# Two-step groups for the attention work inside an expert loop

**Trace summary.** How to read it: one execution, slowest core, us unless ns; L and a number is a source line. 1 busy time by engine, 2 the same in 40 slices (tenths; PEclk the granted TensorE clock), 3 DMA queues, 4 the chain that set the end, 5 groups by cost and what they waited for, 6 DMA issues and landing times.

```text
span 974.6 us, 18507 instructions
## 1 busy us (share of the span) xinstructions
PE 947.3 (97%) x6059; PEld 786.2 (81%) x6059; DVE 562.6 (58%) x1102; ACT 457.2 (47%) x996; POOL 638.6 (66%) x572
## 2 busy tenths in 40 slices
PE   8899999999999999999999999999999999999995
PEld 5587888888888888888888888888898988897532
DVE  6765555555565675565555555766565555555602
ACT  6754544554454574544444444544344434432312
POOL 5877667667678897666666677897857666651000
PEclk9999999999999999999999999999999999999998
DMA  9822232332232332332232221237212212137896
GB/s 285 255 69 69 91 98 79 90 102 74 90 109 69 91 106 73 91 108 69 90 115 61 90 86 44 67 96 278 82 61 68 71 58 86 44 132 277 347 391 235
DMA packets 86419, 116.90 MB, mean 120 GB/s; under 512 B 6224, under 2 KB 56912, under 8 KB 86368
## 3 DMA queue, kind: packets, MB, share of 16 engines
q1 hardware_dynamic: 84752, 109.89, 34.7%
q0 software_dynamic: 1616, 6.36, 1.7%
HBM read 111.51 MB, written 4.72 MB: 119 GB/s over the span
## 4 chain that ended last, share of the span: by engine, by line
PE 81%; POOL 9%; issue 3%; DVE 2%; ACT 1%; DVEq 0%; POOLq 0%; ACTq 0%
PE banks L1483 37%; PE banks L1464 31%; PE banks L1407 2%; PE banks L1357 2%; POOL xt L736 2%; POOL h_lo L726 2%; PE banks L1647 2%; PE banks L1620 1%; POOL ws_lo L706 1%; PE banks L1381 1%; POOL w_lo L706 1%; POOL xT_lo L742 1%; PE banks L1383 1%; PE banks L1545 1%; POOL pr L675 1%
## 5 line engine op out<-in xcount | busy, mean ns | idle before, releaser
L1168 DVE SCALAR_TENSOR_TENSOR acc<-banks,prob,acc 128x512 f32<-128x512 f32 x288 | 215.8, 749 | 193.6 <-PE banks L1483 193.4
L1483 PE MATMUL banks<-w_hi,h_hi 128*128 128x512 f32 x576 | 226.3, 393 | 2.7 <-POOL h_lo L726 1.7
L1483 PE MATMUL banks<-w_hi,h_lo 128*128 128x512 f32 x576 | 228.2, 396 | 0.0
L1483 PE MATMUL banks<-w_lo,h_hi 128*128 128x512 f32 x576 | 227.4, 395 | 0.0
L726 POOL TENSOR_TENSOR h_lo<-c,h_hi 128x384 fp32r<-128x384 f32 x141 | 146.2, 1053 | 117.6 <-ACT c L926 117.6
L924 ACT ACTIVATE h_hi<-c 128x384 fp32r<-128x384 f32 x141 | 73.2, 519 | 148.7 <-PE banks L1483 94.5
L706 POOL TENSOR_TENSOR ws_lo<-w_sum,ws_hi 128x1024 fp32r<-128x1024 f32 x47 | 114.4, 2435 | 41.6 <-ACT ws_hi L900 41.3
L1464 PE MATMUL banks<-xT_hi,ws_hi 128*128 128x384 f32 x376 | 128.5, 342 | 2.5 <-POOL ws_lo L706 1.8
L1483 PEld LDWEIGHTS banks<-w_hi,h_lo 128*128 128x128 f32 x576 | 107.9, 187 | 23.1
L1464 PE MATMUL banks<-xT_lo,ws_hi 128*128 128x384 f32 x376 | 126.4, 336 | 0.0
L1464 PE MATMUL banks<-xT_hi,ws_lo 128*128 128x384 f32 x376 | 126.1, 335 | 0.0
(11 more groups left out here) (190 smaller groups left out, 1583.4 us busy)
## 6 DMA issues: line engine op xcount, KB each, us to landing
w_raw<-w SPq DMA_DIRECT2D x96, 512.0 KB, 4.2
slot_w<-m2w SPq DMA_DIRECT2D x4, 2048.0 KB, 11.6
slot_early<-m2w POOLq DMA_DIRECT2D x3, 2048.0 KB, 12.4
slot_early<-m2w SPq DMA_DIRECT2D x3, 2048.0 KB, 12.1
v_a<-v_n SPq DMA_DIRECT2D x20, 256.0 KB, 5.4
v_b<-v_n SPq DMA_DIRECT2D x20, 256.0 KB, 5.5
q_a<-q_t SPq DMA_DIRECT2D x10, 288.0 KB, 4.7
k_a<-k_t SPq DMA_DIRECT2D x10, 288.0 KB, 5.6
```

The lines of the kernel that those rows point to most:

```text
L1168: dve.scalar_tensor_tensor(acc[:, tile, :], ps_y[tt % 2][:, :], prob[:, tile, bass.ds(e, 1)], acc[:, tile, :], ALU.mult, ALU.add).then_inc ...
L1483: ins = pe.matmul(ps_y[tt % 2][:, :], hh[:, f, tt * P:(tt + 1) * P], wp[u % 2][:, f, :], start=m == 0, stop=m == 3 * FT - 1)
```

**Old kernel.**

| | before |
|---|---|
| median of 3 runs | 975.59 us (974.69 to 977.96) |
| the profiled execution, its own time | 976.42 us |
| its span in the trace | 974.6 us |
| PE busy | 947.3 us (97%) |
| PE weight loads busy | 786.2 us (81%) |
| POOL busy | 638.6 us (66%) |
| DVE busy | 562.6 us (58%) |
| ACT busy | 457.2 us (47%) |
| chain of waits that ended last | PE 81%, POOL 9%, issue 3%, DVE 2% |
| mean granted PE clock | 0.995 |

**Reference program.**

```python
scores = np.matmul(q, k.transpose(0, 1, 3, 2)) / np.sqrt(64)
rel = pos[:, None] - pos[None, :]
mask = (rel >= 0) & (rel < 128)
scores = np.where(mask, scores - slopes[:, None, None] * np.abs(rel)[None, :, :], -1000000000.0)
attn = np.exp(scores - np.max(scores, axis=-1, keepdims=True))
attn = attn / (np.sum(attn, axis=-1, keepdims=True) + 1e-09)
x = np.matmul(attn, v)                 # (4, 8, 576, 64), then 2304 tokens x 512
p = probs / (probs.sum(-1, keepdims=True) + 1e-09)
for e in range(4):                     # w1[e]: 512 x 1024, w2[e]: 1024 x 512
    out += p[:, e:e + 1] * (np.maximum(x @ w1[e], 0.0) @ w2[e])
```

**Change tried.** In the body the attention steps go in pairs. `ATTEND_AT` and `SCORE_AT` name three places in an expert (pieces 0 or the end, 17, 35); at each, the V products of the two earlier steps run one after the other, and the scores of the next two steps follow. The transposes stay single, at six places. Both steps' scores share banks 3 and 4 side by side, the second half of the transposes goes to bank 5, and so a step's copy of the transposed weights is two instructions. The V products of a pair go to one 256-column piece of bank 5, copied to SBUF once a pair (three copies for six steps, where there were two). The bias of a pair of heads is made once instead of twice, `w2_rest` stands one piece earlier, and the steps of the third pass are in another order. The lead has 28 steps, so that 44 are left for the body. The waits of GpSimd and ScalarE on `s_oc` count copied steps now instead of copies.

```diff
     PLAN = [[((0, 0), (0, 1)), ((0, 2), (0, 3)), ((0, 4), (0, 5)), ((0, 6), (0, 7)), ((0, 8), (1, 2)), ((1, 0), (1, 1))],
             [((0, 3), (0, 4)), ((0, 5), (0, 6)), ((0, 7), (0, 8)), ((1, 0), (1, 1)), ((1, 2), (1, 3)), ((1, 4), (1, 5))],
-            [((0, 6), (0, 7)), ((0, 8), (1, 2)), ((1, 0), (1, 1)), ((1, 3), (1, 4)), ((1, 5), (1, 6)), ((1, 7), (1, 8))]]
+            [((0, 6), (0, 7)), ((1, 0), (1, 1)), ((0, 8), (1, 2)), ((1, 5), (1, 8)), ((1, 3), (1, 4)), ((1, 6), (1, 7))]]
     LAST_A = [max(a for a in range(ATT) if any(w == 0 for w, _ in plan[a])) for plan in PLAN]
     FIRST_B = [min(a for a in range(ATT) if any(w == 1 for w, _ in plan[a])) for plan in PLAN]
     HEADS = [0, 2, 1, 3]
     OUT_STEPS = 4
     STEPS = KD * ATT
-    LEAD = STEPS + 3
+    LEAD = STEPS + OUT_STEPS
...
-        SCORE_BANKS = ([3], [6, 0])
-        OUT_BANKS = ([5], [5, 4])
+            return n if (v + 9) % ATT == 0 and 0 < n <= KD else None
+
+        def bias_buf(n, lead):
+
+            return n % 2 if lead else 0
+
+        def pair_place(n, a):
+
+            return place(n, a - a % 2)
+
+
+
+        LEAD_SCORES = (6, 0)
+        LEAD_OUT = (5, 4)
+        PAIR_OUT = bank[5][:, 0:2 * WIN]
...
         def score_banks(a, lead):
-            sets = SCORE_BANKS[lead]
-            return banks[:, sets[a % len(sets)]:sets[a % len(sets)] + 2, 0:BAND]
+            if lead:
+                return banks[:, LEAD_SCORES[a % 2]:LEAD_SCORES[a % 2] + 2, 0:BAND]
+            return banks[:, 3:5, BAND * (a % 2):BAND * (a % 2) + BAND]
 
         def transposed(a, lead):
+
             if lead:
-                return bank[2 + a % 2].rearrange("p (h k q) -> p h k q", h=2, k=2)
-            return banks[:, 3:5, 2 * WIN:4 * WIN].rearrange("p h (k q) -> p h k q", k=2)
+                both = bank[2 + a % 2].rearrange("p (h k q) -> p h k q", h=2, k=2)
+                return both[:, :, 0, :], both[0:QS, :, 1, :]
+            return banks[:, 3:5, 2 * BAND:2 * BAND + WIN], bank[5][0:QS, 2 * WIN:4 * WIN].rearrange("p (h q) -> p h q", h=2)
+
+        def pair_tokens(p, n, a):
+
+            x = x_raw(p).rearrange("p (i c t) -> p i c t", i=KD, c=4)
+            i = bass.ds(head(p, n), 1)
+            if p == 1:
+                return x_raw(p)[:, bass.ds(head(p, n) * NP + 2 * WIN * (a // 2), 2 * WIN)], PAIR_OUT
+            out_ = PAIR_OUT.unsqueeze(1)
+            if a // 2 == 1:
+                return x[:, i, :, WIN:BAND], out_.rearrange("p o (c t) -> p o c t", c=4)
+            return x[:, i, a // 2:a // 2 + 2, 0:WIN], out_.rearrange("p o (c t) -> p o c t", c=2)
...
-        BODY_S = [0, 9, 17, 26, 35, 43]
+        SCORE_AT = [0, 0, 17, 17, 35, 35]
+        MASK_AT = [0, 1, 17, 18, 35, 36]
+        EXP_AT = [1, 2, 18, 19, 36, 37]
+        INV_AT = [2, 3, 19, 20, 37, 38]
+        NORM_AT = [3, 5, 20, 22, 38, 40]
+        TRANS_AT = [8, 12, 25, 29, 43, 47]
         BODY_END = NQ * len(PIECES)
-        BODY_T = [t + 7 for t in BODY_S]
-        BODY_A = BODY_S[1:] + [BODY_END]
+        ATTEND_AT = [17, 17, 35, 35, BODY_END, BODY_END]
+        OUT_AT = [18, 18, 36, 36, BODY_END, BODY_END]
+        COMB_AT = (3, 19)
...
-            if p + 1 == PASSES or t not in at:
+            if p + 1 == PASSES:
                 return []
-            m = at.index(t)
-            a = (3 + m) % ATT
-            n = KD * (p + 1) + e + m // 3
-            ap = p + 1 + (1 if last and m >= 3 else 0)
-            return [(ap, n, a)] if ap < PASSES else []
+            steps = [(p + 1 + (last and m >= 2), KD * (p + 1) + e + (m >= 2), (OUT_STEPS + m) % ATT)
+                     for m in range(ATT) if at[m] == t]
+            return [s_ for s_ in steps if s_[0] < PASSES]
...
             def pT_copy(p, n, a, lead):
                 act.wait_ge(s_tp, FROM + place(n, a) + 1)
                 act.wait_ge(s_pv, FROM + place(n, a) - 1)
-                m = 1 if is_first(p, a) else 2
-                act.activation(pT[a % 2][:, :, 0:m, :], transposed(a, lead)[:, :, 0:m, :],
-                               ACT.Copy).then_inc(s_ta, 1)
-
-            def out_copy(p, n, a, lead):
+                front, rest = transposed(a, lead)
+                ins = act.activation(pT[a % 2][:, :, 0, :], front, ACT.Copy)
+                if not is_first(p, a):
+                    ins = act.activation(pT[a % 2][0:QS, :, 1, :], rest, ACT.Copy)
+                ins.then_inc(s_ta, 1)
...
+            def pair_copy(p, n, a):
+                act.wait_ge(s_pv, FROM + place(n, a) + 1)
+                act.nop(nofuse=True)
+                act.activation(*pair_tokens(p, n, a), ACT.Copy).then_inc(s_oc, 2)
...
-                dve.wait_ge(s_sc, FROM + place(n, a) + 1)
+                dve.wait_ge(s_sc, FROM + (place(n, a) + 1 if lead else pair_place(n, a) + 2))
                 dve.wait_ge(s_exp, FROM + place(n, a) - 1)
-                dve.wait_ge(s_bias, bias_no(n, a, lead))
+                dve.wait_ge(s_bias, n + 1)
...
-                dve.tensor_copy(pT[a % 2][:, :, 0:m, :], transposed(a, lead)[:, :, 0:m, :]).then_inc(s_td, 1)
+                if lead:
+                    both = bank[2 + a % 2].rearrange("p (h k q) -> p h k q", h=2, k=2)
+                    dve.tensor_copy(pT[a % 2][:, :, 0:m, :], both[:, :, 0:m, :]).then_inc(s_td, 1)
+                    return
+                front, rest = transposed(a, lead)
+                ins = dve.tensor_copy(pT[a % 2][:, :, 0, :], front)
+                if m == 2:
+                    ins = dve.tensor_copy(pT[a % 2][0:QS, :, 1, :], rest)
+                ins.then_inc(s_td, 1)
...
-                        if up is not None and k == 11:
+                        if up is not None and k == 10:
...
-                pe.wait_ge(s_neg, FROM + place(n, a) - len(SCORE_BANKS[lead]) + 1)
+                pe.wait_ge(s_neg, FROM + (place(n, a) - 1 if lead else pair_place(n, a)))
...
             def transposes(p, n, a, lead):
                 pe.wait_ge(s_norm, FROM + place(n, a) + 1)
                 copied(n, a - (2 if lead else 1), lead)
-                dst, buf = transposed(a, lead), pr_of(n, a, lead)
+                if not lead and a % 2 == 0:
+                    pe.wait_ge(s_neg, FROM + place(n, a) + 2)
+                    pe.wait_ge(s_oc, FROM + place(n, a))
+                (front, rest), buf = transposed(a, lead), pr_of(n, a, lead)
                 for h in range(2):
-                    ins = pe.transpose(dst[:, h, 0, :], buf[:, h, 0:P], ident[:, :])
+                    ins = pe.transpose(front[:, h, :], buf[:, h, 0:P], ident[:, :])
                     if not is_first(p, a):
-                        ins = pe.transpose(dst[0:QS, h, 1, :], buf[:, h, P:BAND], ident[:, :])
+                        ins = pe.transpose(rest[:, h, :], buf[:, h, P:BAND], ident[:, :])
                 ins.then_inc(s_tp, 1)
...
             def attend(p, n, a, lead):
-                ps_o = out_bank(n, a, lead)
+                ps_o = out_bank(n, a) if lead else PAIR_OUT
                 copied(n, a, lead)
+                if not lead and a % 2 == 0:
+                    copied(n, a + 1, False)
                 for w, at in ((0, 0), (1, FIRST_B[p])):
                     if a == at:
                         pe.wait_ge(s_v[buf_of(p, n, w)], 48 * loads_of(p, n, w))
-                if a % OUT_STEPS == 0:
-                    pe.wait_ge(s_oc, FROM + out_use(n, a) - (len(OUT_BANKS[lead]) - 1))
+                if lead and a % OUT_STEPS == 0:
+                    pe.wait_ge(s_oc, FROM + out_steps(max(out_use(n, a) - 1, 0)))
                 rhs = pT[a % 2]
                 if is_first(p, a):
                     w = PLAN[p][a][0][0]
-                    c0 = column(p, w, 0)
+                    c0 = column(p, w, 0) if lead else WIN * (a % 2)
                     for h in range(2):
                         ins = pe.matmul(ps_o[h * DH:(h + 1) * DH, c0:c0 + P],
                                         v_sb[buf_of(p, n, w)][:, 0, h * DH:(h + 1) * DH], rhs[:, h, 0, :],
                                         start=True, stop=True, skip_group_check=True)
                 else:
                     for j, (w, t) in enumerate(PLAN[p][a]):
-                        c0 = column(p, w, t)
+                        c0 = column(p, w, t) if lead else WIN * (a % 2) + QS * j
...
-                        for s_ in body_steps(p, e, last, BODY_A, t):
+                        for s_ in body_steps(p, e, last, ATTEND_AT, t):
                             attend(*s_, False)
-                        for s_ in body_steps(p, e, last, BODY_S, t):
+                        for s_ in body_steps(p, e, last, SCORE_AT, t):
                             scores(*s_, False)
-                        for s_ in body_steps(p, e, last, BODY_T, t):
+                        for s_ in body_steps(p, e, last, TRANS_AT, t):
                             transposes(*s_, False)
                         if kind == "down":
                             down(p, e, u, j)
                         elif up is not None:
```

(89 more changed lines are left out.)

**Predicted.** PE was taken to set the pace in passes 0 and 1, busy 552.9 of 556 us at the full granted clock. The sum was 975.6 - 5.1 - 0.5 + 0.5 = 970.5 us, range 967 to 975.

**Effect.** The kernel now needs 1.2% less time.

The changed kernel takes 965.04 us (median of 4 runs, 964.15 to 966.67), against 975.6 us before (974.69 to 977.96): 10.6 us less, a ratio of 0.9883 with a 95% interval of 0.9869 to 0.9897.

What follows compares the result with a forecast made beforehand.

Steps and rivals of the forecast that it cites:

- Entering and leaving the product stream: In passes 0 and 1, entering costs PE 0.12 us and leaving 0.11; 22 fewer interruptions remove about 5.1 us with certainty.
- The change between V products and scores: Inside each interruption on PE, a change of shape estimated at 0.1 us; only 0.5 us counted as gain for the kernel.
- The step moved to the lead: Extra lead step adds 1.1 us of V products and scores plus transposes, body loses as much; 0.5 us counted against.
- The other engines have room.: In passes 0 and 1, POOL 407.6 us, DVE 332.1, ACT 278.6 busy have room; added copies and single bias lie there.
- The way to the other side: Paired ACT exponentials and DVE masks delay hidden activations; PE waits about 0.4 us per pair, kernel near 980 us; slower: 0.09.

**Why the prediction was wrong.**

The direction and the bound were right; the size was half of what came.

**Main cause.** A step of attention makes PE change from expert products on the full array to V products, two side by side on its halves, to scores, four on its quarters, and back. Pairing two steps removes three such changes, and that is nearly all of the gain: 10.3 us, where 5.6 us were forecast for it. V products and scores, with their entries and exits, cost 56.0 us in the body before and 44.2 us after; without the 1.5 us that moved to the lead that is 0.47 us for each of 22 pairs. Added matmuls of no use on halves or quarters of the array cost 0.25 us more at each of 22 places than the same columns on the whole array behind the same waits. So it is the way the array is used, not the waits or the issue, that costs. Transposes that use 64 of the 128 columns, one at a time, cost nothing extra; whether one matmul alone on a part of the array would pay like two side by side was not run.

**Entering and leaving the product stream, forecast 22 x 0.23 = 5.1 us.** Right for the gaps at the edges of a group, and too low for what an interruption costs. The gaps are 0.27 - 0.17 and 0.33 - 0.23 us and are still paid once per pair, so about 0.2 us a pair went by them. But another 0.05 us of entering lies behind the first V products, and 0.11 us of leaving behind the last scores: 0.36 us together.

**The change between V products and scores: the step that failed.** The forecast put it at 0.1 us, and took only a quarter of the sum that followed, 0.5 us for the whole kernel. In the trace the pair saves 0.14 us in its V products (1.08 instead of 1.22 us) and 0.17 us in its scores (0.81 instead of 0.98 us), 0.31 us, more than at the edges. The gaps before and after a group are not all that a change costs: part of it is inside the group's own length. The second two V products start 0.107 us after the first, the later ones every 0.058 us, and the scores 0.158 us after the last. About 0.15 us of the 0.31 us is the change between V products and scores, and the rest belongs to entering and leaving. With the two kinds in turn inside a pair, which adds two changes and nothing else, one place took 2.20 instead of 1.89 us, and the body 3.1 us more over 14 such places: 0.15 us a change at the place read, where the forecast had 0.1 us and counted a quarter of it. Each pair removes one such change as surely as one entry and one exit, so nothing spoke for counting a quarter.

**The step moved to the lead, forecast 0.5 us against the change.** The body lost 1.5 us of V products and scores by it, since the scores of one more step now stand ahead of the first expert product (there they took 0.92 us for two steps, after 0.42 us for one: 0.5 us of the lead's growth). The lead grew by 2.4 us in the one pair of traces, with nearly the same wait for a load in it (2.9 us before, 2.8 us after); since it varied by 4.6 us among six kernels with the same lead, how much of the rest belongs to the step stays open. The transposes cost 18.0 us in all, as before.

**"The other engines have room."** Too coarse: it was read from averages over the passes. At the pass ends POOL held PE up, 1.8 us for one operand at the start of the third pass, and the change put the four subtractions that cause it at piece 19 of 52, which the earlier V products allow. PE's waits in the body fell from 3.9 to 2.0 us. With these subtractions alone back at piece 28, waits of 2.3 us and 1.1 us appeared, the granted clock fell to 0.59 behind the longer one (1.8 us of delay), the body took 5.2 us more and the kernel 968.35 us. The forecast did not count this part at all. That 968.35 us would have lain inside its range is no support for it: the V products and scores still cost 44.2 us in that kernel, so the inner changes were mis-sized there too.

**The way to the other side, two exponentials and two masks in a row that delay the hidden activations.** It did not happen: from 84 us on PE waited in the body for ACT 0.2 us and for DVE 0.7 us in all, and the 1.8 us ahead of that were there before the change too.

The sum after the fact, for the two profiled spans: 10.3 us by pairing, 1.5 us for the work moved out of the body to the lead, 1.9 us of waits (3.9 less 2.0 us), and 0.3 us not assigned, make the 14.0 us of the body; less 2.4 us in the lead, that is the 11.6 us between the spans.

**What to carry to other kernels.**

On a TensorE that is never idle, count how often the work changes between single matmuls and matmuls side by side on parts of the array, and put small matmuls of one form together. The price is best read by comparing one group with a double group: the gaps at the edges show only a part of it. An average of busy time says that an engine has room; whether it has room at a pass end is read from the waits there.

**What the runs showed of the hardware.**

A change between single matmuls and matmuls side by side on parts of the array, or between two such forms, cost PE 0.12 to 0.21 us: 0.12 us with the added matmuls on parts of the array (0.25 us for two changes), 0.15 us each for the two more changes inside a pair (0.31 us together), 0.16 us as the mean of the three that a pair saves (0.47 us), and 0.21 us from scores to expert products. A part of each lies in the gap before the new kind and a part behind its first matmuls. Transposes, one at a time, cost 0.22 us for two on 128x128 and 0.44 us for four, of which two are on 128x64: no fixed price.

The largest unrest from run to run was a wait in the lead and the clock behind it. In the changed kernel PE waited 2.8 us for the load of `k_a`; in the kernel with matmuls of no use on parts of the array, which come only later, it waited 0.3 us. Busy time by window, the changed kernel first (window, length, then PE, PEld, DVE, ACT, POOL, the granted clock, DMA share, GB/s):

```profile
43.00:46.00 3.00, 0.21 (x8) 0.04 (x4) 0.60 (x1) 1.23 (x7) 3.00 (x5) 1.00 1.04 358
46.00:50.00 4.00, 4.00 (x48) 2.49 (x50) 2.33 (x11) 2.27 (x8) 2.12 (x4) 0.71 0.90 220
```

```profile
43.00:46.00 3.00, 2.94 (x46) 1.92 (x48) 1.97 (x10) 2.29 (x10) 3.00 (x5) 1.00 1.12 320
46.00:50.00 4.00, 3.72 (x66) 2.56 (x64) 4.00 (x15) 3.06 (x12) 3.84 (x5) 1.00 0.30 73
```

After the idle stretch the mean granted clock from 46 to 50 us was 0.71, a mix of 1.2 and 2.4 GHz; where PE had not idled it stayed at 1.00, that is 2.4 GHz. The first expert product started at 69.83 us in one and at 66.12 us in the other. In the kernel with added matmuls on the whole array the wait was 2.9 us, the clock from 46 to 50 us 0.50, that is 1.2 GHz throughout, and the start the latest of all, 70.71 us. The Trainium skill, page "TensorE: Matmul & The Clock Gate", section "What's actually happening", has the clock at 1.2 GHz when idle and at 2.4 GHz when busy, and nothing between; the mean of 0.71 agrees if the stretch holds both.

The same happened inside the body. With the four POOL subtractions back at piece 28 PE waited 2.3 us for `ws_lo`, and the granted clock of the window behind it was 0.59 (626 to 630 us); in the kernel before, PE waited 1.8 us at the same place and the clock stayed at 1.00 (634 to 642 us). A stall of that size can cost nearly as much again in slow products, here 1.8 us.
